# Plain fp32 attention for the first two tiles of a fused attention and two-mixture kernel

**Profile.** One profiled execution on the slowest core, in us unless ns is written; L12 is line 12 of the kernel. 1 busy time (PEld: TensorE's weight loads), 2 busy tenths in 40 slices (PEclk: granted clock), 3 DMA queues, 4 the chain that ended last, 5 costly groups with the idle time before them and its releaser, 6 DMA issues. The chain is left out here.

```text
span 854.6 us, 12912 instructions
## 1 busy us (share of the span) xinstructions
PE 827.8 (97%) x4527; PEld 740.9 (87%) x4527; DVE 544.0 (64%) x1115; ACT 416.5 (49%) x795; POOL 212.3 (25%) x252
## 2 busy tenths in 40 slices
PE   5889999999999999999999999999999999999997
PEld 4889999898989999898989999888898778888885
DVE  6674675743378786438777645885545775798443
ACT  5774675632346363334646321252345454687441
POOL 6774423411133242214232100001000222121210
PEclk9889999999999999999999999999999999999999
DMA  6444453532244352314434220434631597994400
GB/s 221 147 161 163 138 182 106 169 102 80 74 137 152 120 195 73 103 51 146 137 99 141 94 75 29 144 123 151 248 120 38 188 372 264 385 344 146 143 34 30
DMA packets 51583, 124.40 MB, mean 146 GB/s; under 512 B 5207, under 2 KB 5223, under 8 KB 51376
## 3 DMA queue, kind: packets, MB, share of 16 engines
q1 hardware_dynamic: 47200, 112.90, 38.8%
q0 software_dynamic: 2576, 7.39, 2.4%
q10 hardware_dynamic: 1728, 3.15, 1.0%
HBM read 117.12 MB, written 7.08 MB: 145 GB/s over the span
## 5 line engine op out<-in xcount | busy, mean ns | idle before, releaser
L1626 PE MATMUL bank<-xTh,w1h 128*128 128x384 f32 (+2 forms) x544 | 180.5, 332 | 3.5 <-DVE xTl L1370 2.0
L1628 PE MATMUL bank<-xTh,w1l 128*128 128x384 f32 (+2 forms) x544 | 179.0, 329 | 0.0
L1627 PE MATMUL bank<-xTl,w1h 128*128 128x384 f32 (+2 forms) x544 | 178.9, 329 | 0.0
L1063 ACT ACTIVATE hTh<-bank 128x384 fp32r<-128x384 f32 (+2 forms) x136 | 64.2, 473 | 183.9 <-PE bank L1628 183.7
L1626 PE MATMUL bank<-w2h,hTh 128*128 128x512 f32 x384 | 152.9, 398 | 0.0
L1628 PE MATMUL bank<-w2h,hTl 128*128 128x512 f32 x384 | 150.7, 392 | 0.0
L1627 PE MATMUL bank<-w2l,hTh 128*128 128x512 f32 x384 | 150.2, 391 | 0.0
L1384 DVE SCALAR_TENSOR_TENSOR hTl<-bank,hTh 128x384 fp32r<-128x384 f32 (+2 forms) x136 | 72.0, 531 | 86.9 <-ACT hTh L1063 86.3
L1626 PEld LDWEIGHTS bank<-xTh,w1h 128*128 128x128 f32 x544 | 102.6, 189 | 5.1 <-DVE xTl L1370 2.7
L1627 PEld LDWEIGHTS bank<-xTl,w1h 128*128 128x128 f32 x544 | 102.7, 189 | 0.6
L1628 PEld LDWEIGHTS bank<-xTh,w1l 128*128 128x128 f32 x544 | 102.6, 189 | 0.0
(11 more groups left out here) (236 smaller groups left out, 1526.1 us busy)
## 6 DMA issues: line engine op xcount, KB each, us to landing
ring_a<-w1a SPq DMA_DIRECT2D x52, 512.0 KB, 3.8
ring_a<-w2a SPq DMA_DIRECT2D x52, 512.0 KB, 4.1
ring_b<-w1b SPq DMA_DIRECT2D x28, 512.0 KB, 7.5
raw_qk<-qk SPq DMA_DIRECT2D x48, 256.0 KB, 3.5
ring_b_more<-w2b SPq DMA_DIRECT2D x24, 512.0 KB, 6.1
ring_b<-w2b SPq DMA_DIRECT2D x12, 512.0 KB, 5.7
ring_b_more<-w1b SPq DMA_DIRECT2D x8, 512.0 KB, 5.6
raw_v<-v SPq DMA_DIRECT2D x12, 256.0 KB, 2.7
```

What stands on the lines that cost most here:

```text
L1063: eng.activation(hTh[:, f, cols], moe_bank[moe_no["up", u, f] % 3][:, 0:cols.stop - cols.start], ACT.Relu).then_inc(h_hi, 1)
L1626: eng.matmul(o, ah, bh, start=start, stop=False)
L1627: eng.matmul(o, ah, bl, start=False, stop=False)
L1628: return eng.matmul(o, al, bh, start=False, stop=stop)
```

**Old kernel.**

- time, median of 3 runs: 855.71 us (855.27 to 855.77)
- profiled execution, its own time: 856.37 us
- span of that execution: 854.6 us
- TensorE matmul busy: 827.8 us (97%)
- VectorE busy: 544.0 us (64%)
- ScalarE busy: 416.5 us (49%)
- GpSimd busy: 212.3 us (25%)

**Task.**

```python
batch, n_heads, seq, head_dim = 2, 8, 768, 64; n_sink, window = 4, 128; D, F = 512, 1024
scores = scale * q @ k.T                      # fp32
keep = (pos[None, :] < n_sink) | ((rel >= 0) & (rel < window))
scores = where(keep, scores, -1e9)
a = softmax(scores)
x = (a @ v)                                   # as 1536 tokens x 512
p = domain_probs / domain_probs.sum(-1)
x1 = sum(p[:, e:e+1] * (relu(x @ w1[e]) @ w2[e]) for e in range(4))
logits = unit(x1) @ unit(expert_emb).T / tau
expert = argmax(logits); gate = softmax(logits)[expert]
out[t] = gate[t] * (relu(x1[t] @ w1b[expert[t]]) @ w2b[expert[t]])
```

**Modification.** The first eight pairs (tiles 0 and 1) read queries and keys from a buffer of their own, qk_w, values from v_w and the turned probabilities from pt_w, all in fp32, with one product per block in place of two or three. Tile 2 still needs the keys and values of tile 1 in two parts: they are made from qk_w and v_w in new steps later in the plan. The loads are put in another order, each pair's first loads in two transfers; the ring of split inputs has two buffers in place of three. The new buffers share memory with emb_b, whose load waits for their last readers.

```diff
-    RAWS = 3 if is_near(n_sink, window) else 2
+    RAWS = 2
-    LOWS = PAIRS if near else 0
+    WHOLE = 2 if near and NB > 2 else 0
+    WHOLE_PAIRS = WHOLE * PAIRS
 def near_attention():
         yield ("mask", 0)
-        yield ("split_qk", 0, 0, True, True)
+        if not WHOLE:
+            yield ("split_qk", 0, 0, True, True)
         yield ("score", 0, 0)
...
-            if t + 2 < UNITS:
+            if WHOLE and WHOLE_PAIRS <= t + 2 < WHOLE_PAIRS + PAIRS:
+                yield ("split_whole_k", t + 2 - WHOLE_PAIRS)
+            if WHOLE_PAIRS <= t + 2 < UNITS:
                 yield ("split_qk", *divmod(t + 2, PAIRS), True, True)
-            if 2 * PAIRS < t < UNITS and t % PAIRS == 1 or t == 2:
+            if 2 * PAIRS < t < UNITS and t % PAIRS == 1 or t == (PAIRS + 2 if WHOLE else 2):
                 yield ("split_v", max(t // PAIRS, 1))
...
             if t == 2:
+                yield ("mask", 2 if WHOLE else 3)
+            if t == 4 and WHOLE:
                 yield ("mask", 3)
...
+                qk_w = sb("qk_w", [P, H, P + KV * P], F32, at_first)
+                v_w = sb("v_w", [P, max(WHOLE, 1), D], F32, at_first)
+                pt_w = sb("pt_w", [P, PB, 4 * P], F32, at_first)
...
+        def load_whole(eng, once, n):
+            g, p = divmod(n, PAIRS)
+            if g:
+                once.wait_ge(scored, 2 * (n - PAIRS + 1))
+            for c in range(2):
+                eng.dma_start(qk_place(qk_w, g, p)[:, c, :, :], qk[g, :, p, c, :, :]).then_inc(whole_in[p], 16)
 def sp_program(eng):
+            if WHOLE:
+                load_whole(eng, once, 0)
+                load_whole(eng, once, 1)
+                load_whole_v(eng, 0)
+                load_whole(eng, once, 2)
+                load_w(eng, once, 0)
+                load_whole(eng, once, 3)
+                load_w(eng, once, 1)
+                load_whole_v(eng, 1)
             for step in plan:
+                if kind == "score" and PAIRS * step[1] + step[2] + PAIRS < WHOLE_PAIRS:
+                    load_whole(eng, once, PAIRS * step[1] + step[2] + PAIRS)
+                if kind == "score" and WHOLE and step[1:] == (0, PAIRS - 1):
+                    load_v(eng, once, WHOLE)
+                    load_sinks(eng, once, 0)
+                    for n in range(RAWS):
+                        load_qk(eng, once, n)
 elif kind == "up" and near and step[1:] == (1, 0, 0):
+                    if WHOLE:
+                        once.wait_ge(weighed, pair_turned(WHOLE_PAIRS - 1))
+                        once.wait_ge(whole_k_lo, PAIRS)
+                        once.wait_ge(v_lo, v_nth(WHOLE - 1))
                     eng.dma_start(emb_b...)
 # GpSimd
+                elif kind == "split_whole_k":
+                    heads, place = slice(2 * step[1], 2 * step[1] + 2), k_place(WHOLE - 1)
+                    once.wait_ge(whole_k_hi, step[1] + 1)
+                    eng.tensor_tensor(k_l[:, heads, place], qk_w[:, heads, P + place.start:P + place.stop],
+                                      k_h[:, heads, place].bitcast(F32), ALU.subtract).then_inc(whole_k_lo, 1)
 # ScalarE: turn
-                    eng.copy(pt_h[:, n % PB, r, 0:full], turn_bank[:, 0:full]).then_inc(pt_hi, 1)
+                    if n < WHOLE_PAIRS:
+                        eng.copy(pt_w[:, n % PB, 0:full], turn_bank[:, 0:full]).then_inc(pt_lo, 1)
+                    else:
+                        eng.copy(pt_h[:, n % PB, r, 0:full], turn_bank[:, 0:full]).then_inc(pt_hi, 1)
 # VectorE: the low parts of the first four pairs, and of the turned probabilities of the first eight, are gone
 # TensorE: score
+                            if n < WHOLE_PAIRS:
+                                rows = slice(h * DH, (h + 1) * DH)
+                                last = eng.matmul(o, qk_w[rows, head, 0:P], qk_w[rows, head, P + lo:P + hi],
+                                                  start=True, stop=True)
+                                continue
                             eng.matmul(o, q_hl[:, head, :], k_h[:, head, lo:hi], start=True, stop=False)
                             last = eng.matmul(o, q_hl[:, head, :], k_l[:, head, lo:hi], start=False, stop=True)
 # TensorE: weigh
+                        if n < WHOLE_PAIRS:
+                            last = eng.matmul(o, v_w[:, j, pair_cols(p)], pt_w[:, n % PB, both],
+                                              start=opens and p % 2 == 0, stop=closes and p % 2 == 1)
+                            continue
```

More of the change, by code:

```diff
@@ L135, in pair_loads @@
             if near:
-                for i in range(NB):
+                for i in range(0 if b else WHOLE, NB):
                     for p in range(PAIRS):
@@ L168, in near_attention @@
         yield ("mask", 0)
-        yield ("split_qk", 0, 0, True, True)
+        if not WHOLE:
+            yield ("split_qk", 0, 0, True, True)
         yield ("score", 0, 0)
-        yield ("split_qk", 0, 1, True, True)
+        if not WHOLE:
+            yield ("split_qk", 0, 1, True, True)
         yield ("mask", 1)
-        yield ("mask", 2)
-        yield ("split_v", 0)
+        if not WHOLE:
+            yield ("mask", 2)
+            yield ("split_v", 0)
         for t in range(UNITS + 3):
@@ L202, in near_attention @@
                 yield ("score", *divmod(t + 1, PAIRS))
-            if t < PAIRS + 2:
+            if t < 6:
                 yield ("warm", t)
@@ L522, in gated_sink_attention_moe_moe @@
             sink_t = sb("sink_t", [96, P], F32R, where)
+            with ExitStack() as at_first:
+                qk_w = sb("qk_w", [P, H, P + KV * P], F32, at_first)
+                v_w = sb("v_w", [P, max(WHOLE, 1), D], F32, at_first)
+                pt_w = sb("pt_w", [P, PB, 4 * P], F32, at_first)
             x1_back = sb("x1_back", [P, D], F32, where)
@@ L571, in gated_sink_attention_moe_moe @@
         qk_in = [sem(f"qk_in{k}") for k in range(RAWS)]
+        whole_in = [sem(f"whole_in{k}") for k in range(PAIRS)]
+        whole_k_hi, whole_k_lo = sem("whole_k_hi"), sem("whole_k_lo")
+        whole_v_in = [sem(f"whole_v_in{k}") for k in range(WHOLE)]
         v_in, ks_in, vs_in = sem("v_in"), sem("ks_in"), sem("vs_in")
@@ L642, in k_place, with v_nth @@
             return slice(j % KV * P, (j % KV + 1) * P)
+        v_first = max(WHOLE - 1, 0)
+        def v_nth(g):
+            return g - v_first + 1
         def v_place(g):
@@ L671, in load_qk, with qk_place, load_whole_v @@
             eng.dma_start(raw_qk[:, n % RAWS, :, :, :], qk[g, :, p, :, :, :]).then_inc(qk_in[n % RAWS], 16)
+        def qk_place(into, g, p):
+            j = 1 + g % NB % KV
+            return into[:, 2 * p:2 * p + 2, 0:P + KV * P].rearrange("p h (c t) -> p c h t", t=P)[:, 0:j + 1:j, :, :]
+        def load_whole(eng, once, n):
[4 more added lines that the diff above has]
+                eng.dma_start(qk_place(qk_w, g, p)[:, c, :, :], qk[g, :, p, c, :, :]).then_inc(whole_in[p], 16)
+        def load_whole_v(eng, g):
+            eng.dma_start(v_w[:, g, :], v[g]).then_inc(whole_v_in[g], 16)
         def load_v(eng, once, g):
-            if g:
-                once.wait_ge(v_lo, g)
+            if g > WHOLE:
+                once.wait_ge(v_lo, v_nth(g) - 1)
             eng.dma_start(raw_v[:, :], v[g]).then_inc(v_in, 16)
@@ L694, in sp_program @@
             once = Once(eng)
-            for n in range(RAWS):
+            for n in range(0 if WHOLE else RAWS):
                 load_qk(eng, once, n)
-            load_v(eng, once, 0)
+            if WHOLE:
[8 more added lines that the diff above has]
+            else:
+                load_v(eng, once, 0)
             for step in plan:
                 kind = step[0]
+                if kind == "score" and PAIRS * step[1] + step[2] + PAIRS < WHOLE_PAIRS:
[5 more added lines that the diff above has]
+                        load_qk(eng, once, n)
                 if kind == "split_qk" and raw_no[step[1:]] + RAWS < len(raws):
                     load_qk(eng, once, raw_no[step[1:]] + RAWS)
-                    if near and raw_no[step[1:]] < RING_A - 1:
+                    if near and not WHOLE and raw_no[step[1:]] < RING_A - 1:
                         load_w(eng, once, raw_no[step[1:]])
-                elif kind == "split_v" and step[1] + 1 < G:
+                elif kind == "split_v" and max(step[1], WHOLE) + 1 < G and step[1] >= WHOLE:
                     load_v(eng, once, step[1] + 1)
-                    if near and step[1] == 0:
+                    if near and not WHOLE and step[1] == v_first:
                         load_sinks(eng, once, 0)
@@ L842, in pool_program @@
                     heads = slice(2 * p, 2 * p + 2)
[L843 to L847, removed]
                     once.wait_ge(qk_hi, n + 1)
@@ L860, in pool_program @@
                         once.wait_ge(q_lo, q_nth(n))
+                elif kind == "split_whole_k":
[3 more added lines that the diff above has]
```

(38 more changed lines are left out.)

**Forecast.** TensorE was taken to bound the steady part (97% busy), but not the start. About 6 us earlier start plus 1 to 2 from the hole, less 2 for plain products and 1 for buffers, left about 5: 850.7 us (846.0 to 854.5).

**Effect.** Change in run time: -0.3%.

The changed kernel takes 852.65 us, median of 8 runs (851.95 to 856.54), the kernel before 855.66 us in the same comparison (854.80 to 856.14): ratio 0.997, 95% interval 0.9957 to 0.9983, some 3 us. The profiled execution after took 851.99 us and the one before 856.37 us, so the two traces lie 4.4 us apart (4.3 by their spans); single executions of both kernels differ by how many stretches TensorE spends at half clock.

A forecast was written before the change was run, and what follows sets the result against it.

The forecast's parts named there:

- The start about 6 us earlier: At the mixture's start: the first "up" product, at 31.58 us before, was to come about 6 us earlier.
- The first score: Ahead of TensorE's first score: a copy and two subtractions leave its 5.92 us wait, so it starts about 1.3 us earlier.
- The reason given for the rest: Before the first "up" product: low parts of queries and keys for four pairs, some 6 us, leave GpSimd, which feeds the scale.
- The hole at 48 us shrinks by 1 to 2 us: Where tiles two and three are attended, TensorE busy 1.74 of 4.00 us between 48 and 52: idle time shrinks 1 to 2.
- 0.5 us a pair for plain fp32 products, 2 us in all: On TensorE: plain products take three to four times a split one's 0.12 us; pairs beside the mixture cost 2 us.
- 1 us for two input buffers: While the third tile is split: two input buffers in place of three may cost 1 us more.
- The moved splits: Beside the third tile: four splits of the second tile's keys add about 3 us of GpSimd work.
- 2 to 3 us more if the clock stays up: On TensorE: if its holes become short enough that the clock stays up, 2 to 3 us more gain.
- The way to slower: At the third tile: moved splits and two buffers starve it, hole grows 6 us, half clock costs 2; 858 us, chance 0.06.

**Why the prediction came out right, and which of its steps did not.**

The prediction was 850.7 us (846.0 to 854.5) and faster; measured were 852.65 us against 855.66, ratio 0.997. Direction and range held. About 3 us of gain came where 5 were forecast.

**Main cause.** The mixture's first "up" product starts 5.6 to 6.6 us earlier (25.98 and 25.01 us in two profiles, 31.58 before), and about 3.3 us of it are lost again between that product and the turn of the ninth pair, a stage that took 14.09 us and now takes 17.3 to 17.4. Two limits hold it side by side. TensorE runs this stretch at half its clock (granted clock 0.51 from 27 to 34 us). Before, the half clock lay ahead of the first "up" product, where lifting it brought that product only 0.9 us forward. And GpSimd, busy for 6.12 of the same 7 us, has 2.0 us of splits there that were moved into this stage. With extra transposes that kept the clock up, the stage took 16.3 us; with the moved low parts left out instead, 17.4; with both, 15.15. So the two are worth 2.2 us together. Most of the other 1.1 us is the dearer plain products, about 0.75 us by the traces; 0.3 us stay open.

The whole difference of the two profiles, 4.3 us, is then 6.6 from the start, less 3.3 in this stage and 0.55 behind the ninth turn, and 1.4 for a second half-clock stretch that was absent in the profile after. That last part is the luck of one execution. Of executions on one chip with the same mean granted clock, 0.997, four of the kernel before took 854.71 to 855.04 us and two of the changed kernel 852.30 and 852.63, so the change is worth about 2.4 us without it.

**The start about 6 us earlier.** Right in size. The first score was to start 1.3 us earlier and started 2.0 earlier (3.89 us in place of 5.92); by the turn of the third pair the lead was 5.6 us (16.18 in place of 21.75). A part of that lead the prediction did not have: TensorE came out of its slow first stretch sooner. Eight transposes took 1.93 us at 8.25 and 11.45 us before, 1.75 at 14.35 and 1.04 only at 18.50; after they took 1.97 at 6.69, 1.45 at 9.32 and 1.09 at 11.34. The reason given for the rest was the time of the splits on GpSimd. With eight subtractions of the shapes of the removed query and key splits put back, awaited by nobody, the product still started at 26.56 us. GpSimd works in the order of the plan: before, it waited 2.35 us for a copy of ScalarE and then split, while the scale of the third pair, ready at 17.38 us, began at 21.09. After, that scale began 0.08 us after its reciprocal. The removed steps carried waits, which by this trace counted for more than their busy time; a kernel with the waits put back was not run.

**The hole at 48 us shrinks by 1 to 2 us.** This step missed. TensorE's wait for the scaled scores before the tenth pair's turn was 2.00 us and is 1.99, and the stretch from the ninth to the tenth turn grew from 6.29 us to 6.84. GpSimd works there without a pause, and the moved split of keys stands ahead of the scale: with the moved low parts left out the stretch took 6.30 us. The next stretch, to the first 256-wide product, went from 17.84 us to 16.43 for another reason, the absent second half-clock stretch; in another execution of the changed kernel, which had it, this took 17.93.

**0.5 us a pair for plain fp32 products, 2 us in all.** The size for a pair was about right, and the number of pairs was not. At full clock a pair's plain scores add 0.3 us between two turns (2.53 in place of 2.22), and its plain weigh 0.15 (0.97 us in place of 0.82 to the second product behind it). But only one pair is scored and four are weighed behind the first "up" product, which makes 0.9 us. No kernel varied these products alone. The Trainium skill, "FP8 and Floating Point Precision", section "TensorE Precision Notes", gives four passes to a true fp32 product. By that, as an estimate, the plain weigh would take a third more than the 0.76 us of three split products for each of two blocks, 0.25 us; the trace shows 0.15. Each plain product stands in the records as two.

**1 us for two input buffers.** Not seen: in the first 76 us ScalarE never waits for raw_qk, only once, for 1.5 us, for a weight piece. Three buffers with the new memory were not tried.

**The moved splits.** Some 3 us of GpSimd's work beside the third tile were named, but had no term in the sum; they came only in the way to slower. They are one of the two limits of the first stage and cost about 0.55 us behind the ninth turn.

**2 to 3 us more if the clock stays up.** This was set as a bonus and did not come about. The half clock came some 5 us later than before and the mixture began some 6 us earlier, so that it now lies over the mixture, where it costs; the sum had no term for that. In the kernel before, keeping the clock up was worth 2.2 us at the first 256-wide product, and 854.25 us in all against 856.30. Apart from those in which the clock changed, every full microsecond that was looked at within a half-clock stretch shows a granted clock of 0.50, and outside it 1.00. In the first 10 to 15 us, though, the rows show 1.00 while eight transposes took nearly twice as long as later. The Trainium skill, "TensorE: Matmul & The Clock Gate", section "What's actually happening", has the same two levels, 2.4 and 1.2 GHz, and the stretches of 1.00 and 0.50 agree.

**The way to slower.** It was that moved splits starve the third tile and a longer half-clock stretch follows. The moved splits do cost there, but they overlap with the half clock in time: together 2.2 us in the first stage and 0.55 behind it, too few to undo 6.

So the forecast lies in its range partly because misses of opposite sign cancelled: the hole, the moved splits and the half clock took more than the sum had, plain products and buffers less.

**What to carry to other kernels.**

When a start-up gets shorter, look at which half-clock stretch and which queue will now lie over the work behind it, and price the stage up to the next common mark of both kernels. A step on an engine that works in order costs its wait as well as its busy time, so taking the step out may pay more than its duration and putting its work back may cost less. Where two limits hold the same stretch, taking either away shows little; take both away before calling one harmless. And the price of another kind of product is read between two marks that hold the same other work, not from its own records: a part of it can fall on the product behind it.

**What the runs showed of the hardware that was not expected.**

- Two plain fp32 products of 256 columns take 0.73 us to the start of the next product, and the six float32r products that they replace 0.76. The cost shows one product later: the product behind the plain ones takes 0.24 us to the next start, and that behind the split ones 0.06. For the scores of two heads it is 0.63 against 0.53 us.
- 43 more transposes in the first 52 us went with a stop of TensorE of 1.8 to 2.1 us some 20 us ahead of the end, and a half clock behind it. Both kernels were 4 to 6 us longer there (788.9 and 790.3 us from the first 256-wide product to the end in place of 784.6). With 29 more in the changed kernel, or 53 in the kernel before, it did not occur. What TensorE stood still for is open; the length of its program is one candidate and was not varied alone.
- Where the clock falls is not tied to the longest hole. After the change TensorE was busy for only 4.69 of 8 us between 44 and 52 us and the clock stayed up in one profile; in a second execution, with TensorE busy for 5.3 of the same 8, it fell just before 52.
- At the start the clock rows do not show how fast TensorE works. Eight transposes took 1.97 us at 6.69 us in the changed kernel and 1.09 at 11.34, while the granted clock in the rows is 1.00 for both; in a half-clock stretch of the kernel before (24.27 us) they took 1.91.
